# Three tiles at once in an mlp's second layer, its blocks around y's transposes, and an output turned round

**Profiler page.** One profiled execution on the slowest core, in us unless ns is written; L12 is line 12 of the kernel. 1 busy time (PEld: TensorE's weight loads), 2 busy tenths in 40 slices (PEclk: granted clock), 3 DMA queues, 4 the chain that ended last, 5 costly groups with the idle time before them and its releaser, 6 DMA issues.

```text
span 822.3 us, 16308 instructions
## 1 busy us (share of the span) xinstructions
PE 784.1 (95%) x6768; PEld 692.4 (84%) x6768; DVE 394.7 (48%) x607; ACT 247.2 (30%) x465; POOL 187.0 (23%) x210
## 2 busy tenths in 40 slices
PE   7878999999999999999999999999999999999998
PEld 6667888887888888889888888888888888888887
DVE  6877778778778777632242232223222222322222
ACT  2452333433434333352232121222122122212112
POOL 6654454545436366420000000000000000000000
PEclk9998999999999999999999999999999999999999
DMA  9632252443424435231010110101010100001001
GB/s 277 211 114 85 91 168 90 128 134 99 155 91 146 148 97 168 65 116 58 1 39 1 40 30 9 39 1 38 1 38 0 38 4 34 0 0 39 1 0 39
DMA packets 27175, 58.26 MB, mean 71 GB/s; under 512 B 2560, under 2 KB 16000, under 8 KB 27136
## 3 DMA queue, kind: packets, MB, share of 16 engines
q1 hardware_dynamic: 27136, 57.71, 21.7%
HBM read 48.26 MB, written 9.44 MB: 70 GB/s over the span
## 4 chain that ended last, share of the span: by engine, by line
PE 66%; issue 16%; POOL 11%; DVE 3%; DMA 2%; ACT 1%; SPq 0%; POOLq 0%; ACTq 0%; DVEq 0%
PE out_ps L939 6%; PE out_ps L937 6%; PE gate_ps L938 6%; PE gate_ps L939 6%; PE out_ps L938 6%; PE gate_ps L937 6%; PE val_ps L939 6%; PE val_ps L937 6%; PE val_ps L938 6%; POOL rk_sb L484 2%; POOL vrk_sb L496 2%; PE h_ps L937 2%; PE h_ps L939 2%; POOL gv_lo L445 2%; POOL vrk_sb L489 2%
## 5 line engine op out<-in xcount | busy, mean ns | idle before, releaser
L895 DVE TENSOR_TENSOR prod<-gate,val_ps 128x512 f32<-128x512 f32 x71 | 48.8, 687 | 258.5 <-ACT gate L631 258.5
L631 ACT ACTIVATE gate<-gate_ps 128x512 f32<-128x512 f32 x71 | 42.5, 599 | 277.9 <-PE val_ps L939 277.8
L939 PE MATMUL out_ps<-wo_hi,prod_lo 128*128 128x384 f32 x288 | 97.1, 337 | 0.0
L937 PE MATMUL out_ps<-wo_hi,prod_hi 128*128 128x384 f32 x288 | 97.0, 337 | 0.0
L938 PE MATMUL out_ps<-wo_lo,prod_hi 128*128 128x384 f32 x288 | 96.7, 336 | 0.0
L939 PE MATMUL gate_ps<-y_hi,gv_lo 128*128 128x512 f32 (+1 forms) x219 | 86.0, 393 | 0.0
L938 PE MATMUL gate_ps<-y_lo,gv_hi 128*128 128x512 f32 (+1 forms) x219 | 85.8, 392 | 0.0
L937 PE MATMUL val_ps<-y_hi,gv_hi 128*128 128x512 f32 (+1 forms) x219 | 84.7, 387 | 0.0
L939 PE MATMUL val_ps<-y_hi,gv_lo 128*128 128x512 f32 (+1 forms) x219 | 84.6, 386 | 0.0
L937 PE MATMUL gate_ps<-y_hi,gv_hi 128*128 128x512 f32 (+1 forms) x219 | 84.6, 386 | 0.0
L938 PE MATMUL val_ps<-y_lo,gv_hi 128*128 128x512 f32 (+1 forms) x219 | 84.6, 386 | 0.0
(11 more groups left out here) (112 smaller groups left out, 1599.0 us busy)
## 6 DMA issues: line engine op xcount, KB each, us to landing
vrk_sb<-in_vrk SPq DMA_DIRECT2D x24, 672.0 KB, 6.4
rk_sb<-in_rk SPq DMA_DIRECT2D x24, 448.0 KB, 4.0
wq_sb<-in_w SPq DMA_DIRECT2D x24, 227.5 KB, 2.8
y_scratch<-yt_sb SPq DMA_DIRECT2D x36, 128.0 KB, 2.4
y_raw<-y_scratch SPq DMA_DIRECT2D x6, 768.0 KB, 4.4
gv_raw<-in_w_gate_val SPq DMA_DIRECT2D x20, 192.0 KB, 6.2
out<-out_sb SPq DMA_DIRECT2D x5, 768.0 KB, 3.6
wo_raw<-in_w_out SPq DMA_DIRECT2D x1, 2304.0 KB, 8.9
```

Source lines behind the costliest of these rows:

```text
L631: nc.scalar.activation(gate[:, i, :], gate_ps[i][:, :], ACT.Sigmoid).then_inc(gate_ready, 1)
L895: nc.vector.tensor_tensor(prod[:, i, :], gate[:, i, :], val_ps[i][:, :], ALU.mult).then_inc(prod_ready, 1)
L937: nc.tensor.matmul(out_ap, hi, w_hi, start=first, stop=False)
L939: return nc.tensor.matmul(out_ap, lo, w_hi, start=False, stop=last)
```

**Starting point.**

- time, median of 3 runs: 827.09 us (826.85 to 827.29)
- the profiled execution: its time, its span: 824.08 us, 822.3 us
- TensorE busy, matmuls: 784.1 us (95%), 6768
- VectorE busy: 394.7 us (48%), 607 instructions
- ScalarE busy: 247.2 us (30%), 465 instructions
- GpSimd busy: 187.0 us (23%), 210 instructions
- mean granted TensorE clock: 0.996

**Reference program.**

```python
for t in range(S):
    cur = einsum('bhd,bhe->bhde', u[None] * k[t], v[t])
    y[t] = einsum('bhd,bhde->bhe', r[t], state + cur)
    state = w[t][..., None] * state + einsum('bhd,bhe->bhde', k[t], v[t])
x = y as rows of (batch, step), 384 columns
h = x @ w_in                                  # 384 -> 1024
e = exp(h - max(h)); solu = h * e / (sum(e) + 1e-9)
ln = (solu - mean(solu)) / sqrt(var(solu) + 1e-6) * g_ln
x = ln @ w_out                                # 1024 -> 384
out = (sigmoid(x @ w_gate) * (x @ w_val)) @ w_out2   # 384 -> 1536 -> 384
```

**Modification.**

- The first mlp's second layer works on three tiles at once: a block is 8 x 3 matmuls on 384 tokens, there are 24 blocks in place of 36, and each step from step 4 on has exactly one. In most steps k slices 0 to 3 of the block stand before y's transposes and 4 to 7 behind them.
- The first stage is written out, without a hardware loop; its first four steps have an order and fill-in matmuls (keep_warm) of their own.
- VectorE makes solu before it takes y out; the state is decayed and the factors are summed before x_lo; normalise is two halves with an event each. ScalarE makes x_hi behind the square. w_mid_lo is made on GpSimd alone.
- The output has its columns in the rows of out_ps: 9 matmuls of 512 tokens in place of 12 of 384 columns, three banks in place of four; it is stored turned round, and the host turns it back.

```diff
+    T3 = 3
+    BLOCKS = TILES // T3 * KD
...
+            def mlp1_part(i, k0, k1):
+                j, buffer = i % KD, i // KD % 2
+                bank = mlp1_bank(i)
+                cols = slice(j * P, (j + 1) * P)
+                if k0 == 0:
+                    at_least(pe, yt_kept, i - 1 if i >= BLOCKS - 2 else i)
+                for k in range(k0, k1):
+                    if j == 0 and k % (KF1 // 2) == 0:
+                        pe.wait_ge(lnt_lo_ready, (i // KD * T3 + T3 - 1) * 2 + k // (KF1 // 2) + 1)
+                    if i == 0:
+                        pe.wait_ge(w_mid_lo_made, k + 1)
+                    last = three_pass(bank[:, 0:T3 * P], w_mid_hi[:, k, cols], w_mid_lo[:, k, cols],
+                                      lnt_hi[buffer][:, k, :, :], lnt_lo[buffer][:, k, :, :], k == 0, k == KF1 - 1)
+                if k1 == KF1:
+                    last.then_inc(mlp1_done, 1)
...
+            def first_step(n, b):
+                scores_inputs(n)
+                scores(n, b)
+                transpose_k(n, b)
+                if n == 0:
+                    keep_warm(4)
+                else:
                     w_in_product(n)
+                if live(n, 2):
+                    transpose_ln_first(n, b)
+                y_inputs(n, b)
+                y_product(n, b)
+                state_delta(n, b)
+                y_product_late(n, b)
+                keep_warm((6, 5, 4, 8)[n])
+                transpose_y(n)
+                if live(n, 2):
                     transpose_ln_second(n, b)
+                keep_warm((4, 5, 2, 2)[n])
+
+            def step(n, b):
+                if n < B:
+                    first_step(n, b)
+                    return
+                i = block_of(n)
+                scores_inputs(n)
+                scores(n, b)
+                if not state_ends(n):
+                    transpose_k(n, b)
+                if n == B:
+                    keep_warm(6)
+                transpose_ln_first(n, b)
+                w_in_product(n)
+                transpose_ln_second(n, b)
+                y_inputs(n, b)
+                y_product(n, b)
+                if state_ends(n):
+                    mlp1_part(i, 0, 2)
                     y_product_late(n, b)
+                    mlp1_part(i, 2, 4)
+                else:
+                    state_delta(n, b)
+                    y_product_late(n, b)
+                    mlp1_part(i, 0, 4)
+                transpose_y(n)
+                mlp1_part(i, 4, KF1)
...
             def normalise(m, b):
                 at_least(dve, rstd_ready, m - 1)
-                nc.vector.tensor_scalar(solus[b % 2], solus[b % 2], neg_mean[:, :], rstd[:, :],
-                                        ALU.add, ALU.mult).then_inc(ln_ready, 1)
+                for half in range(2):
+                    part = solus[b % 2][:, half * HALF:(half + 1) * HALF]
+                    nc.vector.tensor_scalar(part, part, neg_mean[:, :], rstd[:, :],
+                                            ALU.add, ALU.mult).then_inc(ln_ready, 1)
...
                 if live(m, 2):
                     invert_sum(m)
+                    make_solu(m, b)
                 if live(m, 1):
                     keep_y(m)
-                if live(m, 2):
-                    make_solu(m, b)
-                ends = isinstance(m, int) and state_ends(m - 1)
-                if live(m, 1) and not ends:
-                    update_state(m, b)
+                    if not state_ends(m - 1):
+                        update_state(m, b)
+                if live(m, 0):
+                    decay_state(m, b)
+                    sum_factors(m, b % 2)
+                if live(m, 1):
                     x_lo_part(m)
-                if live(m, 0) and not state_starts(m):
-                    decay_state(m, b)
-                if live(m, 0):
-                    sum_factors(m, p)
                 if live(m, 2):
                     normalise(m, b)
-                if live(m, 1) and ends:
-                    x_lo_part(m)
...
                 i = f % 2
-                for s in blocks:
-                    last = three_pass(out_ps[s][:, 0:DM], prod_hi[i][:, s * P:(s + 1) * P],
-                                      prod_lo[i][:, s * P:(s + 1) * P], wo_hi[:, f, :], wo_lo[:, f, :],
-                                      f == 0, f == KF2 - 1)
+                for j in blocks:
+                    cols = slice(j * P, (j + 1) * P)
+                    last = three_pass(out_ps[j][:, tokens], wo_hi[:, f, cols], wo_lo[:, f, cols],
+                                      prod_hi[i][:, tokens], prod_lo[i][:, tokens], f == 0,
+                                      f == KF2 - 1, skip_group_check=True)
```

More of the change, by code:

```diff
@@ L29, in attention_and_mlps @@
     Q4 = FF2 // DM
-    TOKENS = out.shape[0]
+    TOKENS = out.shape[1]
     GT = 512
@@ L44, in at_least, with run_steps, block_of, block_live @@
         eng.wait_ge(sem, value)
[L46 to L59, removed]
-    def live(n, back):
[L63 to L76, removed]
+    def run_steps(body, *steps):
+        for n in steps or range(TILES):
+            body(n, n % B)
+    def live(n, back):
+        return 0 <= n - back < TILES
+    def block_of(n):
+        return n - B
+    def block_live(n):
+        return 0 <= block_of(n) < BLOCKS and n <= TILES
     def state_starts(n):
-        return isinstance(n, int) and n < B
+        return n < B
     def early_square(n):
-        return isinstance(n, int) and n < 2
+        return n < 2
     def state_ends(n):
-        return isinstance(n, int) and n >= TILES - B
+        return n >= TILES - B
     ctx = ExitStack()
@@ L185, in attention_and_mlps @@
         last_blocks_done = sem("last_blocks_done")
-        last_blocks_kept = [sem(f"last_blocks_kept{s}") for s in range(4)]
+        last_blocks_kept = [sem(f"last_blocks_kept{s}") for s in range(3)]
         with ExitStack() as ph:
@@ L214, in attention_and_mlps @@
                     w_mid_raw = raw
-                lnt_hi.append(tensor(ph, f"lnt_hi{i}", [P, KF1, 2, P], fp32r))
-                lnt_lo.append(tensor(ph, f"lnt_lo{i}", [P, KF1, 2, P], fp32r))
+                lnt_hi.append(tensor(ph, f"lnt_hi{i}", [P, KF1, T3, P], fp32r))
+            for i in range(2):
+                lnt_lo.append(tensor(ph, f"lnt_lo{i}", [P, KF1, T3, P], fp32r))
             w_mid_hi = tensor(ph, "w_mid_hi", [P, KF1, DM], fp32r)
@@ L255, in attention_and_mlps @@
             y_raw, y_hi, y_lo = zip(y_even, y_buffers(1))
-            out_sb = tensor(ph, "out_sb", [P, SUB, DM])
+            out_sb = tensor(ph, "out_sb", [P, KD, GT])
             gate_ps = [psum(ph, f"gate_ps{i}", [P, GT]) for i in range(2)]
             val_ps = [psum(ph, f"val_ps{i}", [P, GT]) for i in range(2)]
-            out_ps = [psum(ph, f"out_ps{i}", [P, 512]) for i in range(SUB)]
+            out_ps = [psum(ph, f"out_ps{i}", [P, GT]) for i in range(KD)]
         def rows(tile, h):
@@ L268, in y_of_heads, with lnt_place, mlp1_bank @@
             return scores_ps[:, h, 0:PAIRS * D]
-        def lnt_place(b):
-            return ((b - 2) // 2) % 2, b % 2
+        def lnt_place(tile):
+            return (tile // T3) % 2, tile % T3
+        def mlp1_bank(i):
+            return lnt_ps if i == BLOCKS - 2 else mlp1_ps
         def flat(ap):
@@ L341, in load_y, with step @@
                   .then_inc(yraw_loaded[p], 16)
-            def step(m, b, c):
+            def step(m, b):
                 p = b % 2
-                if isinstance(m, int) and m == 0:
+                if m == 0:
                     first_loads()
                 if live(m, 0):
-                    if not (isinstance(m, int) and m < 2):
-                        if isinstance(m, int) and state_ends(m - 2):
+                    if not (m < 2):
+                        if state_ends(m - 2):
                             sp.wait_ge(y_done, m - 1)
@@ L357, in step @@
                         load_vrk(m, p)
-                    if isinstance(m, int) and m == 2:
+                    if m == 2:
                         load_w_mid()
-                    if isinstance(m, int) and m == TILES - B:
+                    if m == TILES - B:
                         sp.dma_start(gv_raw[:, 0:B, :], w_gate_val[0:B, :, :].rearrange("a p n -> p a n"))\
                           .then_inc(gv_first_loaded, 16)
-                    if not (isinstance(m, int) and m < B):
-                        if not (isinstance(m, int) and m < B + 2):
+                    if not (m < B):
+                        if not (m < B + 2):
                             sp.wait_ge(gv_split, m - 1 - B)
-                        sp.dma_start(gv_raw[:, bass.ds(m, 1), :],
-                                     w_gate_val[bass.ds(m, 1), :, :].rearrange("a p n -> p a n"))\
+                        sp.dma_start(gv_raw[:, m:m + 1, :],
+                                     w_gate_val[m:m + 1, :, :].rearrange("a p n -> p a n"))\
                           .then_inc(gv_loaded[p], 16)
```

(141 more changed lines are left out.)

187 lines of the change are left out of this document (53 added, 134 removed).

**Outcome.** Faster: a run takes 3.6% less time than it did.

The kernel after takes 796.12 us (median of 4 runs, 795.78 to 796.29), against 826.97 us before (4 runs, 822.51 to 827.29): a ratio of 0.964, 95% interval 0.961 to 0.967, so some 31 us less. The profiled execution took 795.78 us, with a span of 794.1 us and a mean granted clock of 0.997. It is 28.2 us shorter than the profiled span of before, 822.3 us; that profiled execution was itself 3 us under its median.

What follows compares the result with a forecast made beforehand. Matmuls were taken to bound both stages, with TensorE waiting for VectorE's y_sb in every first-stage tile. Sum: 827 - 17 - 2 - 3 - 1 = 804 us, range 795 to 816.

Steps and rivals of the forecast that it cites:

- The first stage's wait: First stage, TensorE idle before y's transposes until y_sb: half an mlp block fills it, 0.9 us per tile over 19 tiles, 17 us.
- VectorE's new order: First stage: no gain; VectorE's work is 11.4 us per tile, under TensorE's 13.5, but waits for exp and rstd leave little room.
- The remaining wait of 0 to 0.3 us: Before y's transposes: with keep_y behind make_solu, they should be ready just about in time, 0 to 0.3 us of wait left.
- The larger matmuls in the mlp blocks: Mlp blocks: 864 matmuls of 256 columns become 576 at 0.176 us, 103.7 to 101.4 us: 2 us saved.
- the beginning: Near the start: written-out first stage and other fill-in matmuls, where the granted clock shows 8 and 9 tenths: 1 us saved.
- The second stage: Second stage: twelve matmuls of 384 columns per step become nine of 512, 0.04 us over 72 steps: 3 us saved.
- Slower, if x_lo: First stage: later x_lo and normalise delay transposes and w_in product 2 us in each of 20 tiles: about 840 us, chance 0.05.

**Why the prediction was right, and where it was wrong.**

**Direction and main cause: right.** Faster was forecast at 804 us, 795 to 816; 796.1 us was measured, 1 us inside the good end. The main cause of the gain is that TensorE no longer waits ahead of y's transposes, because half an mlp block stands there and the new orders on VectorE and ScalarE let the rest keep up. In steps 5 to 19 the kernel before waited there 13.8 us in all (15 waits), the kernel after not once for longer than 0.15 us. With the half block and the orders both undone, and all else of the change kept, the kernel took 813.0 us: the two together give 16.9 us of the 31.

**The first stage's wait, counted as 17 us (0.9 us in 19 tiles): right in sum, by luck, and wrong in its make-up.** The step that failed is that VectorE's new order was counted as no gain. With the half block ahead of the transposes but the old orders, the kernel took 805.1 us: the block alone gives 8 us, the orders the other 9. Covering the wait of 0.8 us moves y's transposes later, and in the old order ScalarE's x_hi, and with it the square, rstd and the normalised rows, move with them: solu was done at 191.13 us there and the mean began at 192.23. TensorE then waits for the normalised rows, and a tile takes 13.90 us instead of 13.52, which makes 5.8 us over steps 5 to 19. Another 5.3 us are lost between step 20 and the first gate matmul, where TensorE waits for x_lo and for the normalised rows; against this, step 5 starts 2.3 us earlier there. The new order makes solu first and the square ahead of x_hi, which takes y out later, in time that the block has just made free. Each part pays for what the other uses up. The count of tiles was off as well: in the trace before, the wait of 0.88 to 0.98 us stands in the 16 steps from 4 to 19, 14.7 us in all, because from step 20 on a block stood ahead of the transposes already. And of the 16.9 us, by the spans of the two profiled executions, 11.3 us lie in steps 5 to 19 and 4.9 us in the stretch from step 20 to the first gate matmul, which the prediction did not count.

**The remaining wait of 0 to 0.3 us: right, and near zero.** y_sb is written at 217.03 us and its transposes begin at 217.09. What the later y_sb costs where no block covers it shows in the kernel with the new orders and the whole block behind the transposes: it took 854.7 us, 28 us longer than the kernel before.

**The larger matmuls in the mlp blocks, counted as 2 us: not measured alone.** In steps 5 to 19 the kernel with both parts undone needs 14.27 us per step, the kernel before 14.69, or 6.4 us over 15 steps. By the two traces, 2.8 us of it are shorter waits of TensorE (12.1 against 14.9 us), and 2.2 us lie between the starts of the mlp blocks' matmuls (65.2 against 67.4); 1.4 us of that is only half an old block that is now done outside these steps. The rest is spread over the small transposes and the scores. In all, 8 us of the 31 (826.97 - 813.01 = 14.0, less 6.0 for the output) are this remainder, for which the prediction had 2 and, for the beginning, 1. The parts of the change behind it were not undone one by one. The split is not clean either: with both parts undone, the stretch from step 20 to the first gate matmul is 4.0 us longer than in the kernel before (66.7 against 62.7).

**The second stage, counted as 3 us: the mechanism right, the size too small.** With the output as before (12 matmuls of 384 columns per step in place of 9 of 512), the kernel took 802.1 us, so the turned output gives 6.0 us. The term took only the difference of the output matmuls themselves, at a pitch of 0.23 us for 512 columns. In the kernel after that pitch is 0.2267 us (27 matmuls in 6.12 us), so the nine take 2.04 us and not 2.07. And in the kernel with the output as before the nine gate matmuls behind the twelve shorter ones took 2.08 us where the nine of val took 2.04. A step loses 0.07 us in the output and 0.04 in gate, 0.11 us in some 70 steps.

**Slower, if x_lo, now behind the state's decay and the square, and the normalised rows behind it hold up TensorE, 0.05 likely: it did not come.** From step 5 to its end the trace of the kernel after shows no wait of TensorE longer than 0.15 us. It was under the old orders, from step 20 on, that TensorE waited for both, x_lo for 3.1 us and the normalised rows for 2.3 us.

The Trainium skill, page "TensorE: Matmul & The Clock Gate", section "Back-to-back issue gap", gives N / 2.4 + 2.5 ns as the gap of isolated single matmuls at the full clock; for a stream of weight loads and matmuls it gives 131 ns at 512 columns. The trace agrees with the form of the first and not with its constant: 0.120, 0.174 and 0.2267 us for 256, 384 and 512 columns are 13 to 14 ns above N / 2.4. It does not agree with the 131 ns. With a constant per matmul, fewer and longer matmuls win for the same columns.

**What to carry to other kernels.**

When a matmul engine waits once per tile for a vector engine, put independent matmuls ahead of the waiting ones, and then order the other engines anew for the later moment, until the matmuls are about as long as the wait would be without them (here 2.2 us against 2.1). Here the matmuls alone gave 8 us, the new orders alone cost 42, and both gave 17. Price such a wait with the clock that follows it, and look at the granted clock behind the wait before taking the wait's length as its cost. When the same columns can be streamed in fewer, longer matmuls by exchanging the two operands, compare the pitch of the matmuls behind them as well.

**What the runs showed of the hardware.**

TensorE's granted clock fell behind a wait of 2.13 us that came once in every tile of 17.2 us: with mlp's block wholly behind y's transposes and the new orders, the matmuls of 384 columns behind the wait ran at a pitch of 0.32 us (1.2 GHz) for about 3 us, with a mean granted clock of 0.73 over 6.21 us, and cost 1.55 us per tile more than at the full clock. With waits of 0.8 to 1.0 us per tile, in steps 5 to 19 of the kernel before and of the one with both parts undone, the granted clock stayed at 1.00. Filling the 2.13 us with products that nobody reads brought the kernel from 854.7 to 828.9 us, with the granted clock at 1.00. The Trainium skill, page "TensorE: Matmul & The Clock Gate", section "What's actually happening", gives these two states of the clock, 1.2 and 2.4 GHz; the two pitches, 0.32 and 0.174 us for 384 columns, agree.

A single wait of that length does not always cost the clock. In step 4 TensorE waited 2.36 us for the normalised rows in the kernel after and 2.34 us in the one with the half block but the old orders, behind the same matmuls. In the profiled executions the clock then fell to 1.2 GHz in the first and not in the second (the wait's end and the 7.73 us from it, the kernel after first; the granted clock stands third from the end):

```profile
57.27 0.66 PE L908 MATMUL lnt_ps<-ident,work 128*128 128x128 f32 x4 [2.36 <-DVE work L683]
57.27:65.00 7.73, 7.72 (x90) 6.33 (x90) 6.99 (x9) 2.09 (x6) 6.49 (x6) 0.78 0.00 0
56.70 0.66 PE L911 MATMUL lnt_ps<-ident,work 128*128 128x128 f32 x4 [2.34 <-DVE work L683]
56.70:64.43 7.73, 7.73 (x124) 6.62 (x125) 7.40 (x9) 2.88 (x6) 6.49 (x6) 1.00 0.01 2
```

So the wait's length alone does not decide it; what does is open.

Matmuls of 512 columns that follow a run of 384-column ones kept a longer pitch, 0.231 us, for nine matmuls, and came back to 0.227 in the next nine, in both kernels with that output. Why is open; nothing here was run to tell it.
